# Eight output steps in every attention tile, two output banks, and one bank for the third transposes

## The edit

Each tile has a slot of eight output steps, from the fifth tile of a pair to the fourth of the next. The slot stands ahead of the third group of transposes. The two output halves of a head go to banks 6 and 7; the third group always has bank 5, and waits for the low part of the tile before. GpSimd's split of the second head's v moves ahead of the second piece of a k split. In the first four tiles the filling transposes ("warm") move along. The last head's steps still stand behind the loop.

```diff
-AV_STEPS = (9, 9, 9, 9, 6, 6, 6, 9, 9)
+AV_STEPS = 8
...
         def fill_bank(g, j):
-            if j < 2:
-                return 3 + j
-            return 5 + g % 2 if g < PAIR * NHEAD // 2 - 1 else 5
+            return 3 + j
...
-        def o_bank(h, u):
-            return 6 if known(h, NHEAD - 1) and u == 0 else 7
+        def o_bank(u):
+            return 6 + u
...
                 if h < LAST:
                     sum_q(h + 2)
-                    split_k(h + 2)
+                    split_k(h + 2, (0,))
+                    split_v(h + 1, 1)
+                    split_k(h + 2, (1,))
...
-                split_v(h + 1, 1)
+                    split_v(h + 1, 1)
...
-                    elif (h >= 1 or u == 1) and h < NHEAD - 1:
-                        pe.wait_ge(o_copied, 2 * h + u)
+                    elif h >= 1:
+                        pe.wait_ge(o_copied, 2 * h + u - 1)
...
-                if g >= 1:
-                    for j in range(NKB):
-
-                        if g >= 2 and j < 2:
-                            pe.wait_ge(p_lo_done, 3 * (g - 2) + j + 1)
+                for j in range(NKB):
+                    if j == NKB - 1:
+                        if g < COMMON:
+                            warm(7, WARM_TILE)
+                        else:
+                            av_of_slot(*divmod(g - COMMON, PAIR))
+                    if g >= 2:
+                        pe.wait_ge(p_lo_done, 3 * (g - 2) + j + 1)
+                    if g >= 1:
                         fill_p(g - 1, j)
-                if i < COMMON and pair >= 1:
-                    for n in range(sum(AV_STEPS[:i]), sum(AV_STEPS[:i + 1])):
-                        av(2 * pair - 1, n)
-                if i < COMMON and pair == 0:
-                    warm(7, WARM_TILE)
-                if i >= COMMON:
-                    for n in range(sum(AV_STEPS[COMMON:i]), sum(AV_STEPS[COMMON:i + 1])):
-                        av(2 * pair, n)
+
+            def av_of_slot(pair, slot):
+                for n in range(AV_STEPS * slot, AV_STEPS * (slot + 1)):
+                    a, step = divmod(n, 4 * KCH)
+                    if 2 * pair + a < NHEAD - 1:
+                        av(2 * pair + a, step)
```

More of the change, by code:

```diff
@@ L556, in pT_and_bank @@
             return (dst[:, int(a), c0:c1, q0:q0 + PARTS], src.rearrange("p (c n) -> p c n", c=c1 - c0))
-        def known(h, value):
-            return isinstance(h, int) and h == value
         def h_last(h):
@@ L950, in k_lo_part, with split_k @@
                 nc.gpsimd.tensor_tensor(st[rows], raw[rows], f32(st[rows]), ALU.subtract).then_inc(k_lo_done[1], 1)
-            def split_k(h):
-                for piece in range(2):
+            def split_k(h, pieces=range(2)):
+                for piece in pieces:
                     pool.wait_ge(k_hi_done, 2 * h - 2 + piece + 1)
@@ L1239, in av @@
                         pe.wait_ge(v_split, h + 1)
-                    own_bank = h == NHEAD - 1 and u == 0
-                    pe.wait_ge(p_lo_done, 3 * (PAIR * (h // 2) + AV_TILES[a][u]) - (0 if own_bank else 1))
-                    if h == NHEAD - 1 and u == 1:
+                    pe.wait_ge(p_lo_done, 3 * (PAIR * (h // 2) + AV_TILES[a][u]) - 1)
+                    if h == NHEAD - 1 and u == 0:
+                        pe.wait_ge(tail_shifted, 1)
+                    elif h == NHEAD - 1:
                         pe.wait_ge(o_copied, 2 * h)
-                    elif h == LAST and u == 1:
-                        pe.wait_ge(tail_shifted, 1)
-                    elif (h >= 1 or u == 1) and h < NHEAD - 1:
-                        pe.wait_ge(o_copied, 2 * h + u)
+                    elif h >= 1:
+                        pe.wait_ge(o_copied, 2 * h + u - 1)
                 if c == KEYS[2] // PARTS and not lo:
@@ L1251, in av @@
                 src = (pT_lo if lo else pT_hi)
-                mm = nc.tensor.matmul(bank[:, o_bank(h, u), 0:QHALF], v_st[a][:, c], src[:, a, c, u * QHALF:(u + 1) * QHALF],
+                mm = nc.tensor.matmul(bank[:, o_bank(u), 0:QHALF], v_st[a][:, c], src[:, a, c, u * QHALF:(u + 1) * QHALF],
                                       start=(i == 0), stop=(i == 2 * KCH - 1))
@@ L1704, in o_out @@
                     if h == LAST and u == 0:
-                        copy(o_all[h % ORING][rows_of(a), cols], bank[rows_of(a), 7, 0:QHALF])
-                    copy(tail_other(a)[:, cols], bank[rows_of(1 - a), o_bank(h, u), 0:QHALF]).then_inc(tail_shifted, 1)
+                        copy(o_all[h % ORING][rows_of(a), cols], bank[rows_of(a), o_bank(u), 0:QHALF])
+                    copy(tail_other(a)[:, cols], bank[rows_of(1 - a), o_bank(u), 0:QHALF]).then_inc(tail_shifted, 1)
                 else:
-                    copy(o_all[h % ORING][:, cols], bank[:, 7, 0:QHALF]).then_inc(o_copied, 1)
+                    copy(o_all[h % ORING][:, cols], bank[:, o_bank(u), 0:QHALF]).then_inc(o_copied, 1)
             def between(pair, i):
@@ L2067, in add_rows @@
                 own = o_all[h % ORING][rows_of(a), cols]
-                part = own if h == LAST and u == 0 else bank[rows_of(a), o_bank(h, u), 0:QHALF]
+                part = own if h == LAST and u == 0 else bank[rows_of(a), o_bank(u), 0:QHALF]
                 nc.vector.tensor_tensor(own, part, tail_other(a)[:, cols], ALU.add).then_inc(o_copied, 1)
```

## The program it belongs to

```python
def _attn_ref(q, k, v):              # (2, 8, 1152, 64) each
    q_pool = q.reshape(B, H, S // 2, 2, D).mean(axis=3)          # 576 queries per head
    scores = scale * np.matmul(q_pool, k.transpose(0, 1, 3, 2))  # 576 x 1152
    scores = scores - np.max(scores, axis=-1, keepdims=True)
    attn = np.exp(scores)
    attn = attn / (np.sum(attn, axis=-1, keepdims=True) + 1e-09)
    return np.matmul(attn, v)
...
x = attention's output as (1152 tokens, 512)
x = _moe_ref(x, ...)      # sigmoid(x @ w_gate) * (x @ w_val) @ w_out
return _moe2_ref(x, ...)  # 8 experts, weighted by normalised gates
```

## The kernel as it stood

| what | value |
|---|---|
| device time, median of 3 | 1230.14 us |
| time of the profiled execution, its span | 1229.82 us, 1228.0 us |
| TensorE busy, share of the span | 1219.0 us, 99% |
| VectorE, ScalarE, GpSimd busy | 66%, 48%, 54% |
| from 136 to 168 us: TensorE, VectorE, ScalarE, GpSimd busy of 32.00 us | 31.55, 29.77, 29.98, 27.02 us |
| granted TensorE clock, all stages | 1.00 |

### One profiled run, no edit

How to read it: one execution, slowest core, us unless ns; L and a number is a source line. 1 busy time by engine, 2 the same in 40 slices (tenths; PEclk the granted TensorE clock), 3 DMA queues, 4 the chain that set the end, 5 groups by cost and what they waited for, 6 DMA issues and landing times.

```text
span 1228.0 us, 20095 instructions
## 1 busy us (share of the span) xinstructions
PE 1219.0 (99%) x7628; PEld 1125.1 (92%) x7628; DVE 811.0 (66%) x1724; ACT 588.9 (48%) x1228; POOL 663.2 (54%) x549
## 2 busy tenths in 40 slices
PE   8999999999999999999999999999999999999999
PEld 8899999999999899998999989989999998998997
DVE  7999999986887236676566376375375376476444
ACT  7999999944434334443443243243243243243221
POOL 6688888919976385553264264254254254254220
PEclk9999999999999999999999999999999999999999
DMA  7555555301111431222222121221221221222112
GB/s 180 144 143 140 141 141 141 101 18 51 42 47 56 133 104 35 70 69 70 69 69 66 60 81 53 69 86 52 70 86 53 69 86 52 69 71 68 52 35 95
DMA packets 91888, 99.39 MB, mean 81 GB/s; under 512 B 6224, under 2 KB 65360, under 8 KB 91792
## 3 DMA queue, kind: packets, MB, share of 16 engines
q1 hardware_dynamic: 91472, 97.76, 28.1%
q10 hardware_dynamic: 320, 0.34, 0.1%
HBM read 88.47 MB, written 2.40 MB: 74 GB/s over the span
## 4 chain that ended last, share of the span: by engine, by line
PE 93%; ACT 5%; issue 1%; DVE 0%; DMA 0%; SPq 0%; DVEq 0%
PE bank L1388 15%; PE bank L1390 14%; PE bank L1389 14%; PE bank L1631 11%; PE bank L1630 11%; PE bank L1632 11%; PE bank L1252 5%; PE bank L1225 4%; PE bank L1266 3%; ACT probs L1744 2%; ACT pT_hi L1658 2%; PE bank L1271 2%; PE bank L1354 1%; PE bank L1356 1%; PE bank L1355 1%; ACT k_st L1683 1%
## 5 line engine op out<-in xcount | busy, mean ns | idle before, releaser
L2353 DVE TENSOR_TENSOR c<-bank,c 128x256 f32<-128x256 f32 (+1 forms) x448 | 197.2, 456 | 281.8 <-PE bank L1390 274.7
L1156 POOL TENSOR_TENSOR w_lo<-w_raw,w_hi 128x512 fp32r<-128x512 f32 x128 | 163.7, 1299 | 288.2 <-ACT w_hi L1658 288.2
L1631 PE MATMUL bank<-w_lo,h_hi 128*128 128x512 f32 x578 | 225.2, 390 | 0.0
L1630 PE MATMUL bank<-w_hi,h_hi 128*128 128x512 f32 x578 | 225.1, 389 | 0.0
L1632 PE MATMUL bank<-w_hi,h_lo 128*128 128x512 f32 x578 | 224.4, 388 | 0.0
L1943 ACT ACTIVATE h_hi<-c 128x256 fp32r<-128x256 f32 (+1 forms) x256 | 112.6, 445 | 159.7 <-DVE c L2353 159.3
L1632 PEld LDWEIGHTS bank<-w_hi,h_lo 128*128 128x128 f32 x578 | 108.5, 188 | 22.9
L1658 ACT ACTIVATE c<-bank 128x256 f32<-128x256 f32 (+1 forms) x64 | 26.2, 410 | 215.1 <-PE bank L1390 215.0
L1630 PEld LDWEIGHTS bank<-w_hi,h_hi 128*128 128x128 f32 x578 | 108.6, 188 | 20.8
L1631 PEld LDWEIGHTS bank<-w_lo,h_hi 128*128 128x128 f32 x578 | 108.6, 188 | 20.1
L1142 POOL TENSOR_TENSOR w_lo<-w_raw,w_hi 128x512 fp32r<-128x512 f32 x64 | 75.6, 1200 | 83.6 <-ACT w_hi L1658 83.6
(11 more groups left out here) (236 smaller groups left out, 3182.5 us busy)
## 6 DMA issues: line engine op xcount, KB each, us to landing
w_raw<-in_moe_w SPq DMA_DIRECT2D x64, 512.0 KB, 3.5
w_raw<-in_moe_w SPq DMA_DIRECT2D x64, 256.0 KB, 3.1
q_raw<-in_q SPq DMA_DIRECT2D x30, 288.0 KB, 6.4
k_raw<-in_k SPq DMA_DIRECT2D x30, 288.0 KB, 5.4
v_raw<-in_v SPq DMA_DIRECT2D x16, 288.0 KB, 3.0
wo_raw<-in_moe_w_out SPq DMA_DIRECT2D x12, 384.0 KB, 3.3
gv_raw<-in_moe_w_gate SPq DMA_DIRECT2D x12, 256.0 KB, 2.9
gv_raw<-in_moe_w_val SPq DMA_DIRECT2D x12, 256.0 KB, 3.3
```

What stands on the lines that cost most here:

```text
L1156: ins = nc.gpsimd.tensor_tensor(w2_lo[:, u % 2, c], w2_raw[:, c], f32(w2_hi[:, u % 2, c]), ALU.subtract)
L1630: nc.tensor.matmul(dst, hh, wh, start=(first and c == 0), stop=False)
L1631: nc.tensor.matmul(dst, hh, wl, start=False, stop=False)
L2353: nc.vector.tensor_tensor(dst[:, 0:w], bank[:, (u + b) % 3, 0:w], other[:, 0:w], ALU.add).then_inc(done, 1)
```

## On the chip

New time over old: 1.0019, so close to no change.

The kernel after takes 1232.43 us (median of 17 runs, 1232.0 to 1232.68), the kernel before 1230.08 us beside it: a ratio of 1.0019, with a 95% interval of 1.0012 to 1.0026. It is 2.35 us slower, a small difference that the interval keeps apart from none. The profiled execution has a span of 1230.6 us for 1228.0 before, at a granted TensorE clock of 1.00 in both.

A forecast was written before the change was run, and what follows sets the result against it. The prediction took the attention loop that closes last as the bound: +1.5 us over eight pairs from the new loop, -0.5 us in the last tile, practically no change. Predicted 1231 us, range 1226 to 1236.

The forecast's parts named there:

- the three engines are nearly even: In attention's loop of 72 tiles three engines are almost even, so the loop that closes last sets the time.
- the new loop through the one bank closes just behind the old: Third transposes wait for VectorE's third subtraction: about 3.2 to 3.3 us against 3.24, +1.5 us over eight pairs.
- put at 0.60 us: VectorE's third subtraction in a tile: three take 1.48 us, the two smaller ones 0.88, so the third 0.60.
- 0.44 assumed: Four third-group transposes at 0.109 us each, between the subtraction's end and the next scores: 0.44 us.
- the 0.05 to 0.15 us put down for two handovers and a restart: In the new loop, an estimate for two handovers and TensorE's restart from idle, together 0.05 to 0.15 us.
- 1.49 assumed: VectorE's minima in the new loop, from the first minimum to the subtraction: 1.49 us.
- The terms as written: New loop: 0.57 us from scores to first minimum, 1.49 of minima, then subtraction 0.60 and transposes 0.44.
- the best case: New loop if TensorE resumes without a restart cost: it closes at about 3.17 us.
- the four tiles from the shared one on hang on ScalarE and stay: The four tiles after the one common to a pair's heads wait on ScalarE, so their time does not change.
- the last tile has five steps fewer, -0.5 us: Attention's last tile has five output steps fewer, which was to save 0.5 us.
- eight steps alone could win at most about 4 us until the exponential closes the loop: Nine-step tiles: at most about 0.1 us less in six tiles of each pair, about 4 us.
- The way to the other side: No TensorE restart cost: nine-step tiles gain 0.07 us each, near 1226 us; faster by over 0.2% had chance 0.28.

## Review

### Why the prediction was right in its mechanism and a little short in its size

The main cause: in the kernel after the third transposes of a tile have one bank only and wait for VectorE's third subtraction of the tile before, which VectorE makes right behind the minimum of the current tile. From subtraction through transposes, scores and minima back to the subtraction is 3.29 us, where a tile with nine steps took 3.24. With that bank and that wait put into the kernel before (the output steps moved ahead of the third transposes, nothing else changed) it took 1232.31 us, beside 1230.41 for the kernel before; with the move alone, without that bank and wait, 1230.2 us, beside 1230.19. The whole change measured 1232.43 us, beside 1230.08.

- That the three engines are nearly even, so that the question is which loop closes last. This held. A ninth output step added to every slot of the kernel after, about 8.9 us of TensorE work, left it at 1232.53 us: TensorE had the 0.13 us of a step to spare in a tile.
- That the new loop through the one bank closes just behind the old, +0.04 us in five tiles of a pair. It closed at +0.05 us in these five (16.46 for 16.22 us). The terms: the subtraction was put at 0.60 us, the distance to the next instruction's start. Its duration is 0.68 us, and TensorE starts 0.74 us after its start, so 0.06 us is the handover. The transposes took 0.41 us to the next scores for 0.44 assumed. No separate cost of TensorE's restart has to be added; the 0.05 to 0.15 us put down for two handovers and a restart came from no row. The minima with the minimum of the three took 1.59 us for 1.49 assumed, as the 0.10 us of that last step was not among the terms. The terms as written (0.57, 1.49, 0.60 and 0.44 us) add up to 3.10, so the 3.17 us of the best case and the 3.2 to 3.3 us of the loop need some 0.07 us more than is written; that this range holds the measured 3.29 is in part luck.
- That the four tiles from the shared one on hang on ScalarE and stay. Their sum nearly stayed (13.63 us for 13.59), but on another path: the wait for the exponential, listed 21 times from 40 to 255 us in the kernel before, is not listed in the kernel after, and the wait for the subtraction is listed 63 times there, for 63 tiles. Two loops of nearly the same length changed places.
- That the last tile has five steps fewer, -0.5 us. This step failed. The five steps are 0.67 us of TensorE's time, but in the last tile the transposes' first weight load comes after 0.73 us of idle time, until the same subtraction is done, where it is 0.20 us in a tile with eight steps; so 0.53 us of the 0.67 became waiting (timeline of the kernel after, its last tile of attention):

```profile
248.42 0.42 PEld L1222 LDWEIGHTS bank<-ident,probs 128*128 128x128 f32 x4 [0.73 <-DVE pT_lo L2033]
```

  With this term near nothing, and 0.28 us a pair over eight pairs, the sum is +2.2 us, against 2.35 measured and about +1 forecast.
- That eight steps alone could win at most about 4 us until the exponential closes the loop. They win nothing that can be told from none. With eight steps, the new order and the moved split of v, but with two banks for the third transposes and no wait (the output of all heads but the last left out), the kernel took 1229.86 us beside 1230.41 before, interval of the ratio 0.9987 to 1.0004, and a pair of heads took 29.82 us as it did before the change. In the tiles with nine steps the loop through ScalarE's first exponential was already nearly as long as TensorE's work: in the kernel before, its read-out ends at 133.76 us and the next scores' weight load starts 0.05 us later; in the run without the wait it starts 0.06 us behind the read-out, with TensorE's loads ahead of it over, so that TensorE waited for the exponential there.
- The way to the other side, that TensorE resumes without a restart cost, the loop closes at 3.17 us and the tiles gain 0.07 us each, 1226 us. This did not come: the resumption was indeed cheap (0.06 us from the subtraction's end), but the subtraction is 0.08 us longer than was put down, the loop closed at 3.29 us, and even without the wait the exponential's loop left a pair of heads at 29.82 us.

What stays argued and not shown: that the full change can't do without the wait. Three banks for scores, two for outputs and four for transposes would make nine. The Trainium skill ("PSUM — Partial Sum Buffer", "Specifications (TRN2)") gives eight per partition, and its section "PSUM bank collisions raise a hardware error" says that two engines must not touch one bank on the same partitions at once, so that free columns beside a bank in use would not serve either. No run here shows it.

### What to carry to other kernels

Where three engines are each above 90% busy, sum the loops from one instruction round to the same instruction of the next tile, and compare them to a few hundredths of a microsecond; evening out the work of one engine wins nothing while another loop closes at the same length. Price a buffer taken away by where its release stands in the releasing engine's order: here a release that had been a tile old moved onto the loop. An engine's added work that changes no time, as the ninth step here, is a cheap proof that the engine has at least that much time to spare.

### What the runs showed that was not expected

- Cutting the nine transposed blocks of a tile into three, three and three in place of two, three and four cost 8 us (1240.29 us). It took away the wait for the subtraction, but ScalarE's two copies ahead of the exponential grew from 0.77 to 0.88 us, and the first of them waited for three transposes and not two, so that the exponential began 0.35 us and not 0.21 us after the minimum of the tile's three pieces began.
- The list of waits can miss a wait that is plainly in the order of time: with the ninth step, the transposes started 0.73 us after the subtraction's start as with eight, but the wait of TensorE's weight loads that is listed 63 times (13.3 us) with eight steps was listed once (0.7 us), because the modelled end of the last matmul covered it. The distance between two weight loads, 0.27 us for 0.13, shows it.
